# Layer 1 of a fused convolution and two-layer feed-forward kernel: the convolution of a tile spread over other steps, with two buffers for its input

## The diff under test

`x_t` gets two buffers, and the output tile of layer 2 takes over its memory. The 14 convolution passes of a tile stand in steps 4 to 7 (3, 3, 2, 1) and, with the body's tile one further, in steps 1 and 2 (2, 3); before they stood in steps 3 to 8 (3, 3, 2, 2, 2, 2). ScalarE takes the high parts of the convolved tile in step 3 instead of step 1, GpSimd the low part of a in step 3 instead of 1, VectorE the low part of b in step 4, behind that step's product g, instead of at the end of step 2.

```diff
@@ -112,7 +112,7 @@
 
 
         x_raw = sb("x_raw", [P, 2, 1024])
-        x_t = sb("x_t", [P, 2, HALO + TOK])
+        x_t = sb("x_t", [P, 2, 2, HALO + TOK])
         past = sb("past", [P, BATCH, 2, HALO])
         mixed = sb("mixed", [P, 2, TOK])
         xa_hi = sb("xa_hi", [P, 2, TOK], F32R)
@@ -125,7 +125,7 @@
         y_a = sb("y_a", [P, TOK])
         y_b = sb("y_b", [DB, TOK])
         y_b_lo = sb("y_b_lo", [DB, TOK])
-        out_t = sb("out_t", [P, BLOCKS, D])
+        out_t = x_t[:].rearrange("p b a n -> p (b a n)")[:, 0:BLOCKS * D].rearrange("p (q d) -> p q d", q=BLOCKS)
         ident = sb("ident", [P, P])
         taps = sb("taps", [P, 2, TAPS])
         tap_stat = sb("tap_stat", [P, 3, 2])
@@ -390,9 +390,14 @@
         slot1, before1 = slot_plan(LEAD + 1)
         slot2, before2 = slot_plan(LEAD, 1)
         assert slot2[0] == (slot1[PAIRS - 1] + 1) % 3
-        mix_steps = {3: 3, 4: 3, 5: 2, 6: 2, 7: 2, 8: 2}
-        assert sum(mix_steps.values()) == MIX
-        EARLY_MIX = -(-MIX // (LEAD + 1))
+        mix_steps = [(4, 0, 3), (5, 3, 6), (6, 6, 8), (7, 8, 9), (1, 9, 11), (2, 11, 14)]
+        EARLY_MIX = [(0, 3), (3, 5), (5, 7), (7, 9)]
+        assert mix_steps[-1][2] == MIX and EARLY_MIX[-1][1] == 9
+
+        def mixes_of(k, next_tile):
+
+            spans = [range(m0, m1) for at, m0, m1 in mix_steps if at == k and (at < 3) == next_tile]
+            return spans[0] if spans else range(0)
 
         def is_late(c):
 
@@ -452,10 +457,10 @@
 
             turned = slots[slot1["turn"]][:].rearrange("p (a n) -> p a n", a=2)
             act.wait_ge(x_turned, tiles(i, t + 1))
-            if not (isinstance(i, int) and i * BATCH + t == 0):
-                act.wait_ge(mix_step, tiles(i, t, MIX))
-            act.activation(x_t[:, :, 0:HALO], past[:, t % BATCH], ACT.Copy).then_inc(x_taken, 1)
-            act.activation(x_t[:, :, HALO:], turned, ACT.Copy).then_inc(x_taken, 1)
+            if not (isinstance(i, int) and i * BATCH + t < 2):
+                act.wait_ge(mix_step, tiles(i, t - 1, MIX))
+            act.activation(x_t[:, t % 2, :, 0:HALO], past[:, t % BATCH], ACT.Copy).then_inc(x_taken, 1)
+            act.activation(x_t[:, t % 2, :, HALO:], turned, ACT.Copy).then_inc(x_taken, 1)
             act.wait_ge(x_taken, i * (3 * BATCH) + 3 * t + 1)
             act.activation(past[:, t % BATCH], turned[:, :, TOK - HALO:], ACT.Copy).then_inc(x_taken, 1)
 
@@ -517,12 +522,12 @@
                     round_turns(i, c + LEAD)
                 if c < 0:
                     hi_of_weights(EARLY_PIECES + c + LEAD)
-                if c >= 1 and k == 1 and tile_exists(i, t + 1):
+                if c >= 1 and k == 2 and tile_exists(i, t + 2):
+                    take_input(act, i, t + 2)
+                if c >= 1 and k == 3 and tile_exists(i, t + 1):
                     act.wait_ge(mix_step, tiles(i, t + 2, MIX))
                     act.wait_ge(s1.h_ready, pairs(i, PAIRS * t + LEAD))
                     hi_parts(act, s1, mixed[:, 0, :], mixed[:, 1, :], i, t + 1)
-                if c >= 1 and k == 2 and tile_exists(i, t + 2):
-                    take_input(act, i, t + 2)
                 if isinstance(i, int) and c == SPLIT_STEP:
                     act.wait_ge(s1.h_ready, pairs(i, IT_PAIRS - PAIRS))
                     split_mid(act, 0, 0)
@@ -532,7 +537,8 @@
         def mix(dve, i, t, m):
 
             part, k = m % 2, m // 2
-            src = x_t[:, part, k:k + TOK]
+            src = x_t[:, t % 2, part, k:k + TOK]
+            dst = mixed[:, part, :]
             w = taps[:, part, k:k + 1]
             if m == 0:
                 dve.wait_ge(x_taken, tiles(i, t + 1, 3))
@@ -540,11 +546,10 @@
                     dve.wait_ge(s1.x_lo, tiles(i, t))
                     dve.wait_ge(s1.xb_lo, tiles(i, t))
             if k == 0:
-                dve.tensor_scalar(mixed[:, part, :], src, w, None, ALU.mult).then_inc(mix_step, 1)
+                dve.tensor_scalar(dst, src, w, None, ALU.mult).then_inc(mix_step, 1)
             else:
                 dve.wait_ge(mix_step, i * (BATCH * MIX) + MIX * t + m - 1)
-                dve.scalar_tensor_tensor(mixed[:, part, :], src, w, mixed[:, part, :],
-                                         ALU.mult, ALU.add).then_inc(mix_step, 1)
+                dve.scalar_tensor_tensor(dst, src, w, dst, ALU.mult, ALU.add).then_inc(mix_step, 1)
 
         def dve_layer1(dve):
             dve.memset(past[:], 0.0).then_inc(past_zero, 1)
@@ -606,28 +611,27 @@
                 t, k = body(c)
                 if c == 1 - LEAD:
                     dve.wait_ge(w_lo, G_PIECES)
-                mixes = []
-                if c >= 1 and tile_exists(i, t + 2):
-                    first = sum(n for at, n in mix_steps.items() if at < k)
-                    mixes = list(range(first, first + mix_steps.get(k, 0)))
                 if not is_late(c):
                     reduce_turns(i, c + LEAD)
                 if c >= 1 and k == PAIRS - 1:
                     take_output_b(dve, s1, i, t)
                 activation(i, c + 2)
-                for m in mixes:
-                    mix(dve, i, t + 2, m)
+                if c >= 1 and k == 4 and tile_exists(i, t + 1):
+                    lo_part_b(dve, s1, mixed[:, 1, :], i, t + 1)
+                if c >= 1 and tile_exists(i, t + 1):
+                    for m in mixes_of(k, True):
+                        mix(dve, i, t + 1, m)
+                if c >= 1 and tile_exists(i, t + 2):
+                    for m in mixes_of(k, False):
+                        mix(dve, i, t + 2, m)
                 if pair_exists(i, c + 2):
                     g_hi_on_dve(dve, s1, i, c + 2)
                 if is_late(c):
                     reduce_turns(i, c + LEAD)
-                if c >= 1 and k == 2 and tile_exists(i, t + 1):
-                    lo_part_b(dve, s1, mixed[:, 1, :], i, t + 1)
                 if c < 0:
                     lo_of_weights(EARLY_PIECES + c + LEAD)
                 if c < 1:
-                    first = EARLY_MIX * (c + LEAD)
-                    for m in range(first, min(first + EARLY_MIX, MIX)):
+                    for m in range(*EARLY_MIX[c + LEAD]):
                         mix(dve, 0, 1, m)
                 if isinstance(i, int) and c == SPLIT_STEP + 1:
                     lo_part_b(dve, s2, x_raw[:, 0, TOK:2 * TOK], 0, 0)
@@ -648,7 +652,7 @@
                 if c < 1:
                     return
                 t, k = body(c)
-                if k == 1 and tile_exists(i, t + 1):
+                if k == 3 and tile_exists(i, t + 1):
                     lo_part_a(pool, s1, mixed[:, 0, :], i, t + 1)
 
                 if isinstance(i, int) and k in (3, 5, 8) and state["piece"] < PIECES:
@@ -761,7 +765,7 @@
                     load_mid(sp, i, t + 3)
                 sp.wait_ge(out_taken, tiles(i, t + 2))
                 dst = out[t, bass.ds(i * TOK, TOK), :].rearrange("(q p) d -> p q d", p=P)
-                sp.dma_start(dst, out_t[:]).then_inc(s2.stored, 16)
+                sp.dma_start(dst, out_t).then_inc(s2.stored, 16)
                 sp.wait_ge(s2.stored, tiles(i, t + 1, 16))
                 sp.sem_inc(out_free, 1)
 
@@ -825,7 +829,7 @@
                     act.sem_inc(s2.y_free, 1)
                     act.wait_ge(out_free, tiles(i, t + 1))
                     turned = slots[slot2["turn"]][:].rearrange("p (a n) -> p a n", a=2)[:, :, 0:2 * D]
-                    act.activation(out_t[:].rearrange("p (a q) d -> p a (q d)", a=2), turned,
+                    act.activation(out_t.rearrange("p (a q) d -> p a (q d)", a=2), turned,
                                    ACT.Copy).then_inc(out_taken, 1)
 
             return step
```

## The program it belongs to

```python
# attention-like part: x (4, 4096, 192), weight (8, 7)
w = softmax(weight, axis=-1)
x_pad = np.concatenate([np.zeros((B, 6, D)), x], axis=1)
out[b, s, h, g] = sum over k of w[h, k] * x_pad[b, s + k, h, g]
# layer 1
h = x @ w_in
x1 = (h * np.cos(h)) @ w_out
# layer 2
h = x1 @ w_in2
x2 = np.where(h > 0.0, h, np.exp(np.minimum(h, 0.0)) - 1.0) @ w_out2
```

## Baseline

| | us |
|---|---|
| time, median of 3 runs | 2515.07 |
| profiled execution: its own time | 2517.18 |
| profiled execution: span | 2515.2 |
| PE busy in the span | 2446.4 (97%) |
| DVE busy | 1683.8 (67%) |
| ACT busy | 1588.4 (63%) |
| POOL busy | 1371.7 (55%) |
| 160 to 1100 us (most of layer 1): PE busy of 940 | 921.9 |
| 160 to 1100 us: DVE busy | 853.7 |
| 1300 to 2500 us (layer 2): PE busy of 1200 | 1200.0 |

### Its profile

The page is one execution under the profiler, slowest core; times in us unless marked ns, Lnnn a source line. Parts: engine busy times, 40 slices in busy tenths (PEclk is TensorE's granted clock), DMA queues, the critical chain, the costliest instruction groups (busy, mean ns, idle before and its releaser), DMA issues.

```text
span 2515.2 us, 31420 instructions
## 1 busy us (share of the span) xinstructions
PE 2446.4 (97%) x10752; PEld 1981.1 (79%) x10752; DVE 1683.8 (67%) x1808; ACT 1588.4 (63%) x1739; POOL 1371.7 (55%) x596
## 2 busy tenths in 40 slices
PE   5999999999999999999999999999999999999999
PEld 3878778778778787787788888888888888888887
DVE  7999899899898998999764444444444444444443
ACT  4777777777777777776665555555555555555554
POOL 2555555555555555557765555555555555555554
PEclk9999999999999999999999999999999999999999
DMA  3011010010010110101110000000000000000000
GB/s 92 15 30 29 15 29 25 19 29 18 25 29 15 29 29 15 29 21 48 49 30 22 24 29 21 23 29 21 23 29 15 29 21 23 29 21 23 30 13 13
DMA packets 77431, 66.56 MB, mean 26 GB/s; under 512 B 25170, under 2 KB 62034, under 8 KB 77394
## 3 DMA queue, kind: packets, MB, share of 16 engines
q1 hardware_dynamic: 77393, 66.09, 9.1%
HBM read 40.90 MB, written 25.17 MB: 26 GB/s over the span
## 4 chain that ended last, share of the span: by engine, by line
PE 73%; DVE 12%; issue 7%; ACT 4%; POOL 3%; DVEq 0%; DMA 0%; POOLq 0%; SPq 0%; ACTq 0%
PE acc_a L268 20%; PE acc_b L274 13%; PE slot L249 8%; PE slot L250 7%; PE slot L253 7%; PE slot L251 7%; PE slot L252 7%; DVE mixed L546 4%; DVE g L603 3%; POOL g_lo L356 3%; DVE g_hi L344 2%; DVE phase L592 2%; ACT phase L494 1%; ACT phase L502 1%; PE slot L784 1%
## 5 line engine op out<-in xcount | busy, mean ns | idle before, releaser
L356 POOL TENSOR_TENSOR g_lo<-g,g_hi 128x1024 fp32r<-128x1024 f32 x512 | 1250.9, 2443 | 1113.1 <-DVE g_hi L344 916.0
L845 DVE SCALAR_TENSOR_TENSOR g<-phase,slot 128x1024 f32<-128x1024 f32 x256 | 312.8, 1222 | 672.9 <-ACT phase L819 654.8
L817 ACT ACTIVATE phase<-slot 128x1024 f32<-128x1024 f32 x256 | 263.4, 1029 | 508.1 <-PE slot L253 508.1
L485 ACT ACTIVATE phase<-slot 128x1024 f32<-128x1024 f32 x256 | 263.4, 1029 | 255.4 <-PE slot L253 253.6
L249 PE MATMUL slot<-xa_hi,in_a_hi 128*128 128x512 f32 x1024 | 405.4, 396 | 12.4 <-DVE g L603 6.7
L250 PE MATMUL slot<-xa_lo,in_a_hi 128*128 128x512 f32 x1024 | 401.0, 392 | 0.0
L251 PE MATMUL slot<-xa_hi,in_a_lo 128*128 128x512 f32 x1024 | 400.7, 391 | 0.0
L252 PE MATMUL slot<-xb,in_b_hi 128*128 128x512 f32 x1024 | 400.4, 391 | 0.0
L253 PE MATMUL slot<-xb,in_b_lo 128*128 128x512 f32 x1024 | 400.1, 391 | 0.0
L603 DVE TENSOR_TENSOR g<-phase,slot 128x1024 f32<-128x1024 f32 x256 | 310.9, 1214 | 86.0 <-ACT phase L502 85.9
L344 DVE CAST g_hi<-g 128x1024 fp32r<-128x1024 f32 x448 | 346.5, 773 | 11.2
(11 more groups left out here) (71 smaller groups left out, 2504.9 us busy)
## 6 DMA issues: line engine op xcount, KB each, us to landing
x_raw<-in_x SPq DMA_DIRECT2D x32, 384.0 KB, 3.5
out<-out_t SPq DMA_DIRECT2D x32, 384.0 KB, 2.6
mid<-y_a SPq DMA_DIRECT2D x32, 256.0 KB, 2.0
x_raw<-mid SPq DMA_DIRECT2D x32, 256.0 KB, 2.8
x_raw<-mid SPq DMA_DIRECT2D x64, 128.0 KB, 2.9
x_raw<-in_x SPq DMA_DIRECT2D x32, 128.0 KB, 3.2
mid<-y_b SPq DMA_DIRECT2D x32, 128.0 KB, 2.3
stage<-in_moe_w_out SPq DMA_DIRECT2D x4, 512.0 KB, 4.1
```

The source lines that it names most:

```text
L356: pool.tensor_tensor(g_lo[:, c % G_BUFS, :], g[:, c % 2, :], g_hi[:, c % G_BUFS, :].bitcast(F32), ALU.subtract).then_inc(s.g_lo_ready, 1)
```

## Expected

TensorE was taken to bound layer 1; an added wait of 3.4 to 4.6 us less 0.72 gave 2.7 to 3.9 us a tile, 84 to 120 us over 31 tiles: 2615 us predicted, range 2575 to 2660.

## On the chip

Slower: a run takes 10.1% more time than it did.

The changed kernel takes 2772.12 us (median of 4 runs, 2770.05 to 2772.56) against 2515.2 us before (median of 4): ratio 1.1014, 95% interval 1.1 to 1.1028. That is 257 us slower, more than twice what was forecast. The profiled execution spans 2768.0 us at a mean granted clock of 0.968.

What follows compares the result with a forecast made beforehand.

Steps and rivals of the forecast that it cites:

- the split's own time at 0.7 us: VectorE's split of the next tile's second input half: 1.87 us as now, or some 0.7 us without GpSimd beside it (estimate).
- a wait of 3.4 us: Lower end of TensorE's added wait before pair 0 of the next tile, forecast at 3.4 to 4.6 us a tile.
- a gain of 22: Layer 1: passes moved to steps 1 and 2 end TensorE's wait for g's low part, at most 0.72 us a tile.
- 4.0 to 5.2 us late: Pair 0 of the next tile, held by the split behind pair 6's product, starts at 653.9 to 655.1 instead of 649.90.
- 0.6 us: Three convolution passes no longer precede pair 6's reduction on VectorE, giving back 0.6 us or so a tile.
- The rival that VectorE's order alone was to blame: Follow-up theory: moving only VectorE's low part of b to step 3's end removes TensorE's wait almost wholly, about 2540 us.

## Review

### Why the prediction was right in its direction and wrong in its size

The forecast was 2615 us, slower by 84 to 120 us; measured were 2772 us, slower by 257. The main cause is the one that it named: the split of the next tile's input stands too late in program order, and TensorE waits for it at the first pair of every tile. With the tiles at their old addresses and the split moved one step sooner the kernel took 2525.6 us instead of 2714.7: the late split costs 189 us. Putting the tiles back to their old addresses, with the new order kept, took 57 us off (2772.1 to 2714.7). The last 11 us stayed with the passes' new steps and the second buffer.

With the split's own time at 0.7 us, as it came out (0.69 measured with GpSimd idle), the forecast's sum gives its lower end: a wait of 3.4 us over 31 tiles, 105 us, less a gain of 22, 84 us. Against that, some 37 us were missing in the wait (142 us in all, as worked out below), 47 in the clock, 57 in the layout, and the gain of 22 us became a loss of 11. Two of these were mis-sized (the wait and the gain); the clock and the layout stood in the sum at nothing, without a reason.

- *The wait itself: right in kind, too small.* The forecast had the split 4.0 to 5.2 us late and took 0.6 us off, because three convolution passes no longer precede the reduction of pair 6. Measured: 4.9 us a tile, about 150 us more than before. The step that failed is that 0.6 us: instead of 0.6 us sooner, pair 6's product came 0.8 us later. The passes did not vanish; three of them now stand in step 2, ahead of pair 4's high part and pair 5's reduction, and took 3.39 us there. They held pair 5's reduction back by 2.2 us against TensorE (it began 5.8 us ahead of the point at which TensorE was free for the next tile, 8.0 before). Between the reductions of pairs 5 and 6 the missing passes did give back 1.35 us (5.29 us instead of 6.64). So pair 6's product ended 4.15 us behind TensorE's free point (670.23 and 666.08), against 3.33 us in the trace of the kernel before. These are rows of the traces; no run moved the passes alone.
- *The clock behind the wait: left out.* TensorE, idle for 4.85 us, was granted half its clock for the next 3 us: matmuls 0.43 us apart instead of 0.233, 1.4 us a tile. Between the run with the late and with the early split at the old addresses, the waits of TensorE for the split, for g and for its two parts differ by 142 us (184.6 against 42.3); the other 47 us of the 189 are 1.5 us a tile, which agrees. The Trainium skill, "TensorE: Matmul & The Clock Gate", section "What's actually happening", states that the engine has two clock levels, 1.2 and 2.4 GHz, and falls to the lower when idle; the windows of this trace (0.51 behind the pause, 1.00 around it) agree.
- *The layout: left out.* The forecast summed only what moves in order. The doubled x_t also moves every tile allocated behind it, and matmuls then started 0.233 us apart instead of 0.227, in layer 2 too, where no instruction changed: 1207.1 us between its first and last output transposes, 1176.1 before, 1175.6 with the old addresses. In the kernel before, 32 unused bytes ahead of g_hi alone cost 31 us (2547.1 us). About half of the cost (31 of 57 us) fell in a layer that the forecast did not look at.
- *The gain: there, and given back.* Moving passes off the last steps did end much of the old wait for the low part of g (29.5 us to 7.2 in the changed kernel, to 12.9 with early split and old addresses). But at the loop's edge, every fourth tile, VectorE then stood still for up to 3.6 us, with 3.0 to 4.2 us between the loop's two instructions (0.2 to 0.3 before), and TensorE waited for the product behind it. In the run with early split and old addresses, 10.9 us slower than before, these pauses and the half clock behind them cost 17 us between 160 and 1100 us, where the waits for the low part of g gave 11 back; with smaller delays TensorE lost 10 us more there than before. So the new order of the passes brought nothing even without the late split. That the pause at the loop's edge comes from fetching instructions agrees with the transfers (30 between 200 and 1140 us, none before), but no run shows it.
- *The rival that VectorE's order alone was to blame* did not hold: with its part of the split alone put ahead of pair 6's product (2708.3 us against 2737.4 at the same addresses) TensorE waited 117.7 us for GpSimd's part instead.

Open: which property of the addresses sets the spacing. With 32 unused bytes behind x_t layer 2 took 1186.1 us, with 96 bytes 1202.5, with the changed kernel's own layout 1207.1; starts on multiples of 64 or 128 bytes do not order these.

### What to carry to other kernels

Before an operation is moved in program order, follow its consumer and its neighbours, at the new place as well as at the old one. Here the last operation that makes an input ready was put behind a chain of five (rounding, reduction, fold, sine, product) of the pair that TensorE had only just finished, with two pieces of TensorE's work of 2.27 us to hide it in; the rows of before were enough to see that. And passes taken from one place in the chain were put ahead of another link of it. A pause of TensorE of nearly 5 us costs more than its length, since the work behind it starts at half clock (1.4 us here). And a change that alters the size of a tile also moves all tiles behind it: compare the spacing of matmuls in a stage that the change doesn't touch, and give new buffers a place that leaves the old ones where they were.

### What the runs showed of the hardware that was not expected

The spacing of 512-column matmuls at full clock depended on where tiles lie: 0.227 us at the old addresses, 0.233 us in the changed kernel, and between 0.229 and 0.232 us in three layouts that differ from one of these two by unused bytes (layer 2's instructions are the same in all). Pairs of layer 2, where TensorE never waits, show it throughout. It carried over to matmuls whose own operands had not moved: with only g_hi, g_lo and later tiles shifted by 32 bytes, the first product's first five matmuls took 0.232 us each and its last five 0.226.

VectorE's subtraction of two tiles (64 x 512) took 0.69 us with GpSimd idle. Begun while GpSimd was at a subtraction of its own, it ended 0.56 us behind that one and took 1.90 us; GpSimd's next subtraction, begun 0.59 us before VectorE's ended, took 1.72 us instead of 1.26.

The same two instructions of the loop on VectorE's sequencer stood 0.2 to 0.3 us apart before the change and 3.0 to 4.2 us apart, at each of six passes, in the run with early split and old addresses, with 30 transfers of instructions between 200 and 1140 us instead of none.
